# Layer 1 of an MLP in Strassen's manner: seven block products for two tiles of hidden channels

### What does this kernel compute?

```python
h = xt @ U @ V
u = x + h.transpose(0, 2, 1)                 # 1536 tokens, 512 channels
ch = np.maximum(u @ w_ch1, 0.0) @ w_ch2      # w_ch1: 512 x 2048, w_ch2: 2048 x 512
return (u + ch).astype(np.float32)
```

### Which lines change?

Layer 1 takes two f tiles at once. The four blocks of w1 (two f tiles by two halves of the input channels, A) and the four blocks of u (two halves of the input channels by two halves of 256 tokens, B) are multiplied by the Winograd form of Strassen's method: seven products of sums, each of six matmuls of 256 columns. VectorE makes the sums S1 to S4 of weight blocks for each pair in each block of tokens, and T1 to T4 of u once per block of tokens; ScalarE and GpSimd round and split them as they did the weights. The results stand in four banks (psO and psT), and VectorE combines them in seven additions of 256 columns, with one copy by ScalarE. The first pair of all is computed directly, one tile with 512 and one with 256 columns. The loops over tiles are unrolled.

```diff
+        def begin_first(g):
+            pe.wait_ge(a_split, g)
+            if g >= 2:
+                pe.wait_ge(u2_done, g - 1)
+            product(banks[0][:, left], g, A11, "B11")
+            pe.wait_ge(s_split, g)
+            pe.wait_ge(t_split, 3 * (g // PAIRS) + 1)
+            product(banks[0][:, right], g, S2, T2).then_inc(six_ready, 1)
+
+        def rest_of_first(g):
+            n = g // PAIRS
+            if g >= 2:
+                pe.wait_ge(c2_done, g - 1)
+            product(banks[1][:, left], g, A12, "B21")
+            pe.wait_ge(t1_split, n + 1)
+            product(banks[1][:, right], g, S1, T1).then_inc(five_ready, 1)
+            if g == 1:
+                pe.wait_ge(hidden_done, 1)
+            product(banks[2][:, left], g, S4, "B22").then_inc(three_ready, 1)
+            pe.wait_ge(t_split, 3 * n + 3)
+            if g == 1:
+                pe.wait_ge(hidden_done, 2)
+            product(banks[3][:, left], g, S3, T3)
+            product(banks[3][:, right], g, A22, T4).then_inc(first_done, 1)
...
+        for g in range(LASTG + 1):
+            begins, ends = g % PAIRS == 0 and g > 0, g % PAIRS == PAIRS - 1
+            if begins:
+                begin_first(g)
+                rest_of_first(g)
+            if not ends:
+                begin_first(g + 1)
+            if begins:
+                second(g, 0)
+            if not ends:
+                rest_of_first(g + 1)
+            if not begins:
+                second(g, 0)
+            second(g, 1)
...
+        def round_s(g):
+            if g > LASTG:
+                return
+            s = g % 2
+            act.wait_ge(s_added, 4 * g)
+            nc.scalar.activation(w_h[s][:, S1:S4 + 1, :, :].rearrange("p a d n -> p (a d n)"),
+                                 s_full[s][:].rearrange("p a d n -> p (a d n)"), ACT.Copy).then_inc(s_rounded, 1)
...
+        for g in range(1, LASTG + 1):
+            n, k = g // PAIRS, g % PAIRS
+            round_second(2 * g - 1)
+            if k == 0:
+                for of in (T2, T3, T4):
+                    round_t(n, of)
+            if k > 0:
+                copy_one(g)
+            round_a(g + 1)
+            round_s(g + 1)
+            if k == 0:
+                round_y(n - 1)
+                copy_one(g)
+            if k == PAIRS - 2 and n + 1 < MLP_BLKS:
+                round_t(n + 1, T1)
+            relu(g, 0)
+            round_second(2 * g)
+            relu(g, 1)
...
+        def add_s(g):
...
+            if g >= 2:
+                dve.wait_ge(first_done, g - 1)
...
+            nc.vector.tensor_tensor(to[S1], a21, a22, ALU.add).then_inc(s_added, 1)
+            nc.vector.tensor_tensor(to[S3], a11, a21, ALU.subtract).then_inc(s_added, 1)
+            dve.wait_ge(s_added, at + 1)
+            nc.vector.tensor_tensor(to[S2], to[S1], a11, ALU.subtract).then_inc(s_added, 1)
+            dve.wait_ge(s_added, at + 3)
+            nc.vector.tensor_tensor(to[S4], a12, to[S2], ALU.subtract).then_inc(s_added, 1)
...
+        for g in range(1, LASTG + 1):
+            n, k = g // PAIRS, g % PAIRS
+            add_u2(g)
+            first_row(g)
+            if k == 0:
+                low_hidden(g, 0)
+            add_u3(g)
+            if k == PAIRS - 1 and n + 1 < MLP_BLKS:
+                for of in (T3, T2, T4):
+                    add_t(n + 1, of)
+            if k > 0:
+                add_s(g + 1)
+                low_hidden(g, 0)
+            second_row(g)
+            if k == 0:
+                low_y(n - 1)
...
+            low_hidden(g, 1)
+            if k == PAIRS - 1:
+                if n + 1 < MLP_BLKS:
+                    for of in (T2, T3, T4):
+                        low_t(n + 1, of)
+                    add_s(g + 2)
+                add_y(n)
...
+        low_a(1)
+        low_s(1)
+        for g in range(1, LASTG + 1):
+            n, k = g // PAIRS, g % PAIRS
+            low_second(2 * g - 1)
+            low_a(g + 1)
+            low_s(g + 1)
+            low_second(2 * g)
+            if n + 1 < MLP_BLKS and 1 <= k <= DT:
+                join(n + 1, k - 1)
```

More of the change, by code:

```diff
@@ L771, in sem @@
     def sem(name):
         return ctx.enter_context(nc.semaphore(name))
[L774 to L777, removed]
+    w_h, w_l, w2_h, w2_l, hid_h, hid_l, t_h, t_l, c_full, one, u2, u_full = (
+        homes[n] for n in ("w_h", "w_l", "w2_h", "w2_l", "hid_h", "hid_l", "t_h", "t_l", "c_full", "one", "u2", "u_full"))
+    PAIRS = FT // 2
+    LASTG = PAIRS * MLP_BLKS - 1
@@ new lines, in channel_mlp @@
+    Q = TOK // 2
+    A11, A12, A22, S1, S2, S3, S4 = range(7)
+    A21 = S1
+    T1, T2, T3, T4 = range(4)
+    s_full, t_full, x_full = (homes[n] for n in ("s_full", "t_full", "x_full"))
+    direct_banks = [psT[:, 0, :], psT[:, 1, :]]
+    banks = [psO[:, 0, :], psO[:, 1, :], psT[:, 0, :], psT[:, 1, :]]
+    left, right = slice(0, Q), slice(Q, TOK)
+    y = [psS[:, dt // 2, dt % 2, 0:TOK] for dt in range(DT)]
+    direct_done = sem("direct_done")
+    six_ready = sem("six_ready")
+    five_ready = sem("five_ready")
@@ L811, in preset, with tokens, moving @@
[L811 to L817, removed]
+    def tokens(n, half):
+        return slice(n * TOK + half * Q, n * TOK + (half + 1) * Q)
+    def moving(n, of):
+        pairs = slice(0, 2), slice(2, 4)
+        if of in ("B11", "B21", "B22"):
+            at = (slice(None), pairs[of[1] == "2"], tokens(n, of[2] == "2"))
+            return x_h[at], x_l[at]
+        if of == T1:
+            at = (slice(None), pairs[0], tokens(n, 1))
+            return x_h[at], x_l[at]
+        return t_h[of - 1][:], t_l[of - 1][:]
@@ L819, in sync_program, with combined, raw_parts @@
+    def combined(n, of):
+        return x_full[:, 0:2, tokens(n, 1)] if of == T1 else t_full[of - 1][:]
+    def raw_parts(k):
+        return [w1_raw[:, 2 * k + f, 2 * d:2 * d + 2, :] for f in range(2) for d in range(2)]
     def sync_program(sp):
[L821 to L824, removed]
         load_expert_weights(sp)
     def tensor_program(pe):
[L828 to L833, removed]
-            for dt in range(DT):
[L835 to L848, removed]
+        def product(to, g, a, of):
+            s = g % 2
+            b_h, b_l = moving(g // PAIRS, of)
+            for d in range(2):
+                for m, (w, b) in enumerate(((w_h, b_h), (w_h, b_l), (w_l, b_h))):
+                    last = nc.tensor.matmul(to, w[s][:, a, d, :], b[:, d, :], start=(d == 0 and m == 0),
+                                            stop=(d == 1 and m == 2))
+            return last
@@ new lines, in direct @@
+        def direct(f):
+            for at in (slice(0, TOK),) if f == 0 else (slice(Q, TOK), slice(0, Q)):
+                for dt in range(DT):
+                    a = ((A11, A12), (A21, A22))[f][dt // 2]
+                    for m, (w, u) in enumerate(((w_h, x_h), (w_h, x_l), (w_l, x_h))):
+                        last = nc.tensor.matmul(direct_banks[f][:, at], w[0][:, a, dt % 2, :], u[:, dt, at],
+                                                start=(dt == 0 and m == 0), stop=(dt == DT - 1 and m == 2))
+                if at.start:
+                    last.then_inc(right_half_done, 1)
+            last.then_inc((direct_done, first_done)[f], 1)
@@ L849, in second @@
+        def second(g, f):
+            n, k = g // PAIRS, g % PAIRS
+            tile = 2 * g + f
+            begins, ends = k == 0 and f == 0, k == PAIRS - 1 and f == 1
+            if tile >= 1:
+                pe.wait_ge(w2_split, tile)
+            pe.wait_ge(hidden_done, tile + 1)
+            for dt in range(DT):
+                if begins and n >= 1:
+                    pe.wait_ge(y_added, DT * (n - 1) + dt + 1)
                 for m, (w, h) in enumerate(((w2_h, hid_h), (w2_h, hid_l), (w2_l, hid_h))):
-                    last = nc.tensor.matmul(y[dt], w[s][:, dt, :], h[s][:], start=(begins and m == 0),
+                    last = nc.tensor.matmul(y[dt], w[f][:, dt, :], h[f][:], start=(begins and m == 0),
@@ L854, in second @@
             last.then_inc(second_done, 1)
[L856 to L863, removed]
-        pe.wait_ge(u_split, NBLK * DT - 3)
-        run_tiles(pe, begin, step, lambda n: None)
+        pe.wait_ge(homes["first_w_split"], 1)
+        pe.wait_ge(u_split, NBLK * DT - 3)
+        direct(0)
+        pe.wait_ge(u_split, NBLK * DT)
+        direct(1)
+        for g in range(LASTG + 1):
[12 more added lines that the diff above has]
+            second(g, 1)
         pe.wait_ge(wvg_split, 1)
@@ new lines, in scalar_program, with add_u2, first_row, add_u3 @@
+        round_second(2 * LASTG + 1)
+        round_y(MLP_BLKS - 1)
+    def vector_program(dve):
+        def add_s(g):
+            if g > LASTG:
+                return
+            a11, a12, a21, a22 = raw_parts(g % PAIRS)
+            to = {a: s_full[g % 2][:, a - S1, :, :] for a in (S1, S2, S3, S4)}
+            at = 4 * (g - 1)
+            if g >= 2:
+                dve.wait_ge(first_done, g - 1)
+            if g < PAIRS:
```

(101 more changed lines are left out.)

294 lines of the change are left out of this document (179 added, 115 removed).

### What did one profiled run look like?

The page is one execution under the profiler, slowest core; times in us unless marked ns, Lnnn a source line. Parts: engine busy times, 40 slices in busy tenths (PEclk is TensorE's granted clock), DMA queues, the critical chain, the costliest instruction groups (busy, mean ns, idle before and its releaser), DMA issues. The chain is left out here.

```text
span 678.7 us, 11574 instructions
## 1 busy us (share of the span) xinstructions
PE 658.4 (97%) x3722; PEld 523.8 (77%) x3722; DVE 356.0 (52%) x822; ACT 383.6 (57%) x786; POOL 275.8 (41%) x225
## 2 busy tenths in 40 slices
PE   6999999999999999999999999999999999999987
PEld 4767767777677668888888888888888978788866
DVE  6678888788787663111141111411114768885582
ACT  6687777777777664333343333433335567676674
POOL 6435445354443025444564445644443013322120
PEclk9799999999999999999999999999999999999999
DMA  4233222232111693000000000000000000000102
GB/s 155 65 93 109 75 63 66 66 110 69 64 65 29 179 331 81 0 0 0 1 0 0 0 0 0 0 0 0 0 0 31 1 1 1 1 1 31 63 1 94
DMA packets 26923, 31.35 MB, mean 46 GB/s; under 512 B 9664, under 2 KB 20880, under 8 KB 26896
## 3 DMA queue, kind: packets, MB, share of 16 engines
q1 hardware_dynamic: 26896, 31.01, 14.6%
HBM read 26.75 MB, written 3.15 MB: 44 GB/s over the span
## 5 line engine op out<-in xcount | busy, mean ns | idle before, releaser
L906 DVE SCALAR_TENSOR_TENSOR hid_l<-psT,hid_h 128x512 fp32r<-128x512 f32 x48 | 33.2, 691 | 207.0 <-ACT hid_h L886 207.0
L434 ACT ACTIVATE probs<-psS,scale_bias 128x768 f32<-128x768 f32 x96 | 95.2, 992 | 30.4 <-DVE scale_bias L522 30.2
L937 POOL TENSOR_TENSOR w_l<-w_raw,w_h 128x512 fp32r<-128x512 f32 x48 | 61.6, 1284 | 98.2 <-ACT w_h L875 98.2
L512 DVE TENSOR_REDUCE negmax<-psS 128x1 f32<-128x768 f32 x96 | 91.6, 954 | 13.0 <-PE psS L332 11.0
L345 PEld LDWEIGHTS psT<-ident,probs 128*128 128x128 f32 x576 | 67.4, 143 | 23.0 <-issue 17.9
L345 PE MATMUL psT<-ident,probs 128*128 128x128 f32 x576 | 82.6, 280 | 2.1 <-ACT w_raw L443 1.2
L886 ACT ACTIVATE hid_h<-psT 128x512 fp32r<-128x512 f32 x48 | 28.8, 600 | 93.7 <-PE psT L836 93.7
L942 POOL TENSOR_TENSOR w_l<-w_raw,w_h 128x512 fp32r<-128x512 f32 x48 | 61.9, 1290 | 34.1 <-ACT w_h L879 34.1
L331 PE MATMUL psS<-k_hh,q_lh 128*128 128x384 f32 x192 | 73.2, 381 | 1.9 <-ACT probs L434 1.6
L836 PE MATMUL psT<-x_h,w_h 128*128 x192 | 74.8, 390 | 0.1
L836 PE MATMUL psT<-x_l,w_h 128*128 x192 | 74.7, 389 | 0.0
(11 more groups left out here) (193 smaller groups left out, 1426.1 us busy)
## 6 DMA issues: line engine op xcount, KB each, us to landing
raw<-qk SPq DMA_DIRECT2D x15, 768.0 KB, 4.6
w_raw<-w SPq DMA_DIRECT2D x16, 256.0 KB, 6.1
w_raw<-w SPq DMA_DIRECT2D x4, 1024.0 KB, 8.2
raw_v<-v_n SPq DMA_DIRECT2D x16, 192.0 KB, 2.3
out<-wqk_raw SPq DMA_DIRECT2D x11, 256.0 KB, 2.0
raw<-qk SPq DMA_DIRECT2D x2, 384.0 KB, 3.7
q_hb<-bits SPq DMA_DIRECT2D x30, 18.0 KB
k_lb<-bits SPq DMA_DIRECT2D x30, 18.0 KB
```

The source lines that it names most:

```text
L434: nc.scalar.activation(probs[j % 3][:].rearrange("p (c n) -> p c n", c=2), psS[:, j % 2, :, 0:HALF], ACT.Exp, bias=scale_bias[:, p, j, 1:2 ...
L512: nc.vector.tensor_reduce(negmax[:, p, j:j + 1], psS[:, j % 2, :, 0:HALF], AXIS.XY, ALU.max, negate=True).then_inc(rowmax_ready, 1)
L906: nc.vector.scalar_tensor_tensor(out=hid_l[s][:], in0=psT[:, s, 0:TOK], scalar=0.0, in1=hid_h[s][:].bitcast(F32), op0=ALU.max, op1=ALU.sub ...
L937: nc.gpsimd.tensor_tensor(w1_l[s][:], w1_raw[:, f, :, :], w1_h[s][:].bitcast(F32), ALU.subtract).then_inc(w1_split, 1)
```

### How long did it take before?

| | us |
|---|---|
| median of 3 runs | 679.27 (679.23 to 680.49) |
| profiled execution, its own time | 680.8 |
| its span in the profile | 678.7 |
| TensorE busy | 658.4 (97%) |
| ScalarE busy | 383.6 (57%) |
| VectorE busy | 356.0 (52%) |
| GpSimd busy | 275.8 (41%) |

### Did it help?

Slower: a run takes 4.6% more time than it did.

The changed kernel takes 710.93 us (709.75 to 712.22) against 679.3 us: a ratio of 1.046, with a 95% interval from 1.044 to 1.048. It is 31.6 us slower, where 5 us faster was forecast. The profiled execution took 710.7 us, with a span of 708.9 us.

What follows compares the result with a forecast made beforehand. TensorE's matmul time, and any wait the new work puts before it, was taken to bound the MLP. The sum was 679.3 - 10.3 + 2 + 2.6 + 1 = 674.6 us; predicted 674 us, range 669 to 681.

Steps and rivals of the forecast that it cites:

- The matmuls' saving: MLP layer 1: seven products take 5.0 us against 5.44 per pair; 0.45 us saved 23 times, net 10.3 us.
- Durations of VectorE's work: Per pair, VectorE gets eleven operations of 256 columns at 0.42 us beside two of 0.69, some 6 us.
- Neither fills up: Per pair of 10.4 us, VectorE needs some 6 us and GpSimd some 7 us, so only the chain matters.
- The strongest way to the other side: Chain 0.5 us longer, GpSimd slowing beside busier VectorE; 21 pairs lose 10 us more, 684 us; chance of slower 0.16.
- the chain of the weight sums: Between pairs: result add and sums, ScalarE's rounding, GpSimd's low parts and handovers before the next pair's products, 6.2 us in all.
- Which wait ends last in a pair: Chain of 6.2 us against 6.15 us of TensorE work: 0.1 us wait for each of 21 pairs, 2 us.
- the 6.15 us of cover: TensorE work during the chain: layer 2 of a pair, 5.44 us, and one product, 0.71 us.
- Block ends and start: New block's first result waits for work on y, 1.3 us at each of two ends; activation sums at start, 1 us.
- The clock: MLP: TensorE was taken as busy at full clock; the forecast sum has no term for a slower clock.

### Why was the prediction wrong?

The measured outcome, 710.9 us against 679.3, has two causes that work on each other. By TensorE's matmul distances, what the change lost in the MLP is 42.6 us against a saving of 10.5 us: about 7 us of waits within the pairs and 5 us of small delays, and some 30 us at the start and the two block ends. First, the change moved an operand. The results of layer 1 are put together in SBUF, so VectorE's low part of each hidden tile reads SBUF twice, and such an instruction and a GpSimd instruction that reads SBUF exclude each other: 1.60 us in place of 0.69, up to 2.48 where it began inside a GpSimd instruction of 2.40 us. With the results put together in PSUM, the order of the work kept, the kernel took 697.4 us, 13.5 us less. Second, at the start of the MLP and at each of the two block ends VectorE's sums, also with both operands in SBUF, stand ahead of what TensorE needs next; it waited 4.8 us and twice 8.1 us, and lost another 9.3 us at 1.2 GHz, nearly all behind these waits. With results in PSUM, the pairs at the start and the block ends computed without Strassen's sums and the rest of that work spread, the kernel took 678.0 us. In the changed kernel's own order, with GpSimd filling zeros in place of the weights' low parts, which reads nothing and is also shorter, it took 679.3 us.

- **The matmuls' saving (right).** 10.3 us were forecast from 0.119 us per matmul of 256 columns (23 x 0.45 less 0.13 is 10.2); the trace has 0.118 us. In the same unrolled code, all 24 pairs computed directly took 685.2 us. With 20 of the pairs by seven products, no wait of over 0.35 us in the MLP and the weights' low parts left out, it was 671.0 us: 14.2 us less, against 20 x 0.58 = 11.6 us reckoned. Beyond the reckoned part, the direct version's matmuls stood further apart in its trace (0.1197 against 0.1176 us for 256 columns, and it has more of the slower ones of 512), 3.2 us in all; why is open.
- **Durations of VectorE's work (the first step that failed).** The forecast took 0.42 us for an operation of 256 columns and 0.69 us for 512 from rows in which one operand stood in PSUM, and used them for all. For the seven result additions it held (0.41 to 0.43 us). For the two low parts, whose operand the change had moved, it did not (1.60 us), nor for the first two weight sums (0.66 and 0.68 us). The row of the kernel before, with `hid_l<-psT,hid_h`, and the diff, with c_full in its place, showed the move. With the operand back in PSUM the instruction took 0.69 us again. That is worth 13.5 us, so it alone does not account for a miss of 36 us.
- **"Neither fills up" (wrong in kind).** VectorE with 6 and GpSimd with 7 of 10.4 us were judged one by one. Where they exclude each other it is the sum that counts. An estimate for a pair from undisturbed durations: GpSimd's 7 us, 1.7 us of weight sums, twice 0.69 us of low parts of the hidden tile, and 1.3 us of joining where there is one, 11.4 of 10.4 us. Pairs with joining took 11.44 us, those of the last block, without it, 10.98 us. The strongest way to the other side named this as GpSimd slowing beside a busier VectorE, at 684 us. The direction was right and the size far too small, since it priced the chain of the weight sums and neither the hidden tile's low part nor the block ends.
- **Which wait ends last in a pair (wrong one).** The forecast looked at the chain of sums, rounding and low part before a pair's second product and gave it 0.1 us a pair. Its own terms (2.2, 1.1, 2.56 and 0.5 us) add up to 6.4 us and not 6.2, which against the 6.15 us of cover makes 0.2 us. That wait was there, 0.16 us. The larger one stood before the third product, 0.6 us, for the bank that the late result additions had to free. A pair took 11.44 us in the first two blocks and 10.98 us in the last, against 10.52 forecast and 10.88 before.
- **Block ends and start (the largest term that was mis-sized).** Forecast 1.3 us for each end and 1 us for the start; measured 8.1 us for each end and 4.8 us for the start, and the half clock behind them. The forecast looked at the first result of the new block. It missed the last pair of the old one, where no product stands between a pair's results and their use: there GpSimd's low part of w2 was queued behind the low part of the next block's weight sums, and TensorE waited 4.4 us.
- **The clock (left out).** The forecast had only short waits in it and so no loss of clock. In the changed kernel the granted clock fell to one half behind the waits that cost 4.2 to 4.5 us and behind those that cost 2.2 us; behind those of 1.5 and 0.6 us it did not. That lost 9.3 us.

Still open: the unrolled code with its new buffers costs 3.8 us when every pair is computed directly, in whole tiles and without sums (682.1 against 678.3 us beside it). Its matmuls of 512 columns are 0.2300 us apart in place of 0.2268 us, which over the MLP's 1,151 distances is 3.7 us; why they are was not tried.

### What carries over to other kernels?

When a change moves an operand from PSUM to SBUF, price each VectorE instruction anew by its operands, not by its columns: here one with both in SBUF took turns with the GpSimd instructions that read SBUF (1.60 us in place of 0.69), so the two engines' busy times have to be added. A stage whose saving is 0.45 us in 10.9 can't pay for a new chain between engines unless the ends of the loop, where no matmuls cover the chain, are planned too; direct iterations there, and the extra work spread over the idle times of others, were worth 19.4 us (697.4 to 678.0), more than the 10.3 us of the algorithm. Count the clock into waits of 2 us and longer, which in the changed kernel were all followed by half clock.

### What did the hardware show that was not expected?

- The lost time of the collision is put down as busy time of both engines: VectorE's busy time fell from 526.3 to 469.7 us with fills on GpSimd, for the same 1111 instructions. A row's mean that has grown was the only sign of this wait: its "idle before" names only ScalarE, as it did before the change.
- Both sides pay. VectorE's instruction ended 0.55 us after the GpSimd instruction that it met, and GpSimd's 512 columns took 1.73 us in place of 1.28 where they met VectorE's.
- With results in PSUM and the pairs at the ends computed directly, a wait of 2.0 us (349.2 to 351.2 us) was followed by eight matmuls of 512 columns about 0.43 us apart, beginning 0.8 us after it. The same wait one block later (443.9 to 445.9 us) was followed by matmuls at a granted clock of 1.00. So a wait well under 4.3 us can cost clock as well, and its length alone does not tell whether it will. The first of them, in the trace of that kernel:

```profile
351.18 0.36 PE L873 MATMUL psO<-t_h,w_h 128*128 128x256 f32 x1 [1.80 <-DVE t_l L1152]
...
351.96 0.61 PE L941 MATMUL psS<-hid_h,w_h 128*128 128x512 f32 x1
352.37 0.63 PE L941 MATMUL psS<-hid_l,w_h 128*128 128x512 f32 x1
```
